# The end of an attention stage in another order, ahead of two mixture layers

## The diff under test

On TensorE, the mix of the last tile but one stands ahead of the turning of the last tile. GpSimd's division of the last tile follows directly on the one before it, and GpSimd no longer rounds the first four weight units; it only computes their remainders. ScalarE rounds the first six units in pairs, the first pair after `take_probT(6)`, two more pairs after `take_x(5)`. In block 0 the sixteen windows begin at units 5 to 55 rather than 5 to 50.

```diff
-ALONE = 4
 for _n in range(len(UNIT_AT)):
-    if _n >= ALONE and _n % 2 == 1 and low_by(_n) == low_by(_n - 1):
+    if HIGHS and _n % 2 == 1 and low_by(_n) == low_by(_n - 1):
         HIGHS[-1] += (_n,)
...
 def window_at(b, v):
-    return 5 + 3 * v if b == 0 else 10 + 46 * v // (BW - 1)
+    return 5 + 50 * v // (BW - 1) if b == 0 else 10 + 46 * v // (BW - 1)
...
# TensorE
-            for u in range(BU):
+            for u in range(BU - 1):
                 turn_prob(u)
                 if u + LEAD < BU:
                     scores(u + LEAD)
                 if u >= 1:
                     mix(u - 1)
+            mix(BU - 2)
+            turn_prob(BU - 1)
             pe.wait_ge(masked, masks(BU - 1))
             hidden(0, 0, 1)
             mix(BU - 1)
...
# GpSimd
-            def weights_alone(n):
-                pool.wait_ge(w_in[n], 16)
-                pool.tensor_copy(wr[:, n, HI, :], wraw[:, n, LO, :]).then_inc(w_hi, 1)
-                pool.wait_ge(w_hi, n + 1)
-                pool.tensor_tensor(wr[:, n, LO, :], wraw[:, n, LO, :], wr[:, n, HI, :].bitcast(F32),
-                                   ALU.subtract).then_inc(w_lo, 1)
...
             normalize(6)
-            weights_alone(0)
             normalize(7)
-            for n in range(1, ALONE):
-                weights_alone(n)
-            weights_low(ALONE, FIRST)
+            weights_low(0, FIRST)
...
# ScalarE
-            highs = [ALONE]
+            highs = [0]
...
             take_probT(BU - 2)
+            weights_high(2)
             take_x(BU - 3)
+            weights_high(6)
             take_probT(BU - 1)
             take_x(BU - 2)
             take_p1(0, 0)
             x_high(act, 0, 6, 0)
             take_x(BU - 1)
-            act.wait_ge(w_hi, ALONE)
-            weights_high(6)
             x_high(act, 0, 5, 1)
```

## The computation

```python
# attention: B, H, S, D = 4, 8, 768, 64; chunks of 32 queries, 16 keys of left and 8 of right context, 8 memory keys
for c in range(nc):
    k_full = np.concatenate([mem_k, k_ctx], axis=2); v_full = ...
    scores = scale * np.matmul(q_c, k_full.transpose(0, 1, 3, 2))
    a = np.exp(scores - np.max(scores, axis=-1, keepdims=True))
    a = a / (np.sum(a, axis=-1, keepdims=True) + 1e-09)
    out[:, :, c_start:c_end] = np.matmul(a, v_full)
# two layers on x of 3072 x 512, with w_in 512 x 2048 and w_out 2048 x 512
h = x @ w_in;  g = h - np.tanh(h);                                   x = g @ w_out
h = x @ w_in;  g = np.maximum(h, 0.0) + alpha * np.minimum(h, 0.0);  out = g @ w_out
```

## Where the time went without the edit

| What | Before |
|---|---|
| Median of three runs | 1086.12 us |
| The profiled execution's own time | 1087.4 us |
| Its span in the profile | 1085.2 us |
| TensorE (PE) busy | 1042.7 us, 96% |
| VectorE (DVE) busy | 851.2 us, 78% |
| ScalarE (ACT) busy | 711.3 us, 66% |
| GpSimd (POOL) busy | 514.5 us, 47% |
| Mean granted TensorE clock | 0.987 of full speed |

### Its profile

One profiled execution on the slowest core, in us unless ns is written; L12 is line 12 of the kernel. 1 busy time (PEld: TensorE's weight loads), 2 busy tenths in 40 slices (PEclk: granted clock), 3 DMA queues, 4 the chain that ended last, 5 costly groups with the idle time before them and its releaser, 6 DMA issues.

```text
span 1085.2 us, 18358 instructions
## 1 busy us (share of the span) xinstructions
PE 1042.7 (96%) x5760; PEld 838.0 (77%) x5760; DVE 851.2 (78%) x1287; ACT 711.3 (66%) x1351; POOL 514.5 (47%) x562
## 2 busy tenths in 40 slices
PE   6879999898999999999999999999899999999998
PEld 5657777776777787888878888866788888888886
DVE  5789888796788887867769588799588789588783
ACT  5665566493656567666677577596477697577763
POOL 5767886008776700589701755202655304655000
PEclk9899999999999999999999999999999999999999
DMA  9936887965867879576776433565433675433663
GB/s 324 312 113 219 245 252 225 287 192 169 281 210 247 269 221 279 159 246 203 239 258 210 156 100 97 183 214 163 155 115 95 219 223 178 156 98 113 194 213 102
DMA packets 191534, 215.16 MB, mean 198 GB/s; under 512 B 19152, under 2 KB 166608, under 8 KB 191440
## 3 DMA queue, kind: packets, MB, share of 16 engines
q1 hardware_dynamic: 191440, 213.99, 63.5%
HBM read 167.78 MB, written 46.14 MB: 197 GB/s over the span
## 4 chain that ended last, share of the span: by engine, by line
PE 77%; DVE 7%; POOL 5%; DMA 4%; SPq 2%; ACT 2%; issue 2%; ACTq 0%; DVEq 0%
PE ps L751 24%; PE ps L753 23%; PE ps L752 23%; POOL wr L1010 3%; PE ps L710 2%; DVE hl L1473 2%; PE ps L733 2%; DMA wraw<-w_scr 1%; DMA qk_sb<-in_qk 1%; PE ps L722 1%; DVE wr L1393 1%; DVE xraw L970 1%; SPq L565 1%; DVE s L1462 1%; POOL prob L984 1%
## 5 line engine op out<-in xcount | busy, mean ns | idle before, releaser
L1010 POOL TENSOR_TENSOR wr<-wraw,wr 128x256 fp32r<-128x256 f32 x380 | 361.0, 978 | 449.5 <-ACT wr L1132 448.0
L1473 DVE TENSOR_TENSOR hl<-s,hl 128x512 fp32r<-128x512 f32 x336 | 234.3, 712 | 65.7 <-ACT hl L1206 64.8
L751 PE MATMUL ps<-xs,wr 128*128 128x512 f32 x672 | 271.1, 403 | 12.1 <-POOL wr L1010 5.5
L751 PE MATMUL ps<-hl,wr 128*128 128x512 f32 x672 | 267.1, 398 | 8.7 <-DVE hl L1473 6.8
L752 PE MATMUL ps<-hl,wr 128*128 128x512 f32 x676 | 265.0, 392 | 0.0
L753 PE MATMUL ps<-xs,wr 128*128 128x512 f32 x672 | 264.1, 393 | 0.0
L753 PE MATMUL ps<-hl,wr 128*128 128x512 f32 x672 | 263.1, 392 | 0.0
L752 PE MATMUL ps<-xs,wr 128*128 128x512 f32 x664 | 260.1, 392 | 0.0
L1132 ACT CAST wr<-wraw 128x512 fp32r<-128x512 f32 (+1 forms) x354 | 206.1, 595 | 74.4 <-DMA wraw<-w_scr 52.4
L1206 ACT CAST hl<-s 128x512 fp32r<-128x512 f32 x336 | 201.3, 621 | 42.0 <-PE ps L753 39.1
L751 PEld LDWEIGHTS ps<-hl,wr 128*128 128x128 f32 x672 | 126.9, 189 | 47.5 <-issue 21.4
(11 more groups left out here) (76 smaller groups left out, 1126.2 us busy)
## 6 DMA issues: line engine op xcount, KB each, us to landing
wraw<-w_scr SPq DMA_DIRECT2D x384, 128.0 KB, 2.7
wraw<-in_w SPq DMA_DIRECT2D x288, 128.0 KB, 2.4
wr<-l_scr SPq DMA_DIRECT2D x192, 128.0 KB, 2.9
quarter<-in_w SPq DMA_DIRECT2D x36, 512.0 KB, 4.4
w_scr<-quarter SPq DMA_DIRECT2D x32, 512.0 KB, 4.3
l_scr<-wr SPq DMA_DIRECT2D x96, 128.0 KB, 2.3
wqk<-in_qk SPq DMA_DIRECT2D x32, 320.0 KB, 3.1
wv<-in_v SPq DMA_DIRECT2D x32, 192.0 KB, 3.6
```

Source lines behind the costliest of these rows:

```text
L751: pe.matmul(ps, w_hi, x_hi_, start=first, stop=False, skip_group_check=True)
L1010: pool.tensor_tensor(wr[:, n % WR, LO, :], wraw[:, n % WR, LO, :], wr[:, n % WR, HI, :].bitcast(F32), ALU.subtract).then_inc(w_lo, 1)
L1473: dve.tensor_tensor(hl[:, m % HR, LO, :], src[:, :], hl[:, m % HR, HI, :].bitcast(F32), ALU.subtract).then_inc(g_lo, 1)
```

## Measured

The edit cost 0.56% of the run time.

The changed kernel takes 1091.93 us, the median of seven runs (1089.61 to 1094.1), against 1086.12 us before (seven runs, 1085.34 to 1089.95). The ratio is 1.0056 with a 95% interval of 1.004 to 1.0071: it is slower by about 6 us. The profiled execution has a span of 1089.8 us, against 1085.2 us.

What follows compares the result with a forecast made beforehand. At the end of the first stage, TensorE was taken as bound by a wait for GpSimd's last division. 1086.1 less 1.06, with an estimated 0.3 us more from the clock, gave 1084.8 us, range 1081.8 to 1087.3.

Steps and rivals of the forecast that it cites:

- 0.3 us for the clock: Whole kernel: an estimated 0.3 us more gained if TensorE's granted clock recovers earlier.
- the term for the new places: Block 0's windows at new places: first three stay, later ones change little; no time entered in the sum.
- moving windows frees nothing there: At 90 to 150 us: TensorE is busy 59.69 of 60 us, so moved windows gain nothing.
- later windows change little: At 195 to 210 us: TensorE idle 1.21 us, DMA share 0.90; little changes, though part of the gain may be lost.
- The way to the other side: Windows' late loads and stores meet full DMA queues; weights wait some 2.5 us, giving 1087.3 us.
- The gain of 1.06 us at the end of the first stage: End of first stage: the mix fills TensorE's idle time, so the last mix starts about 1.06 us earlier.
- all of it moves by that 1.06 us: Behind the last mix: ScalarE's taking of its result and VectorE's sums at 53.71 us come 1.06 us earlier.
- ScalarE's and GpSimd's shifted rounding: ScalarE's three rounding copies, about 0.6 us each, fall into its waits; GpSimd's four copies go away off the path.

## Looking back

### Why the prediction was wrong

The prediction was 1084.8 us: the time before, less 1.06 us for the mix that fills TensorE's idle time, less an estimated 0.3 us for the clock, with nothing for the windows' new places. Slower by over 0.5% had a chance of 0.04. The changed kernel took 1091.93 us.

The main cause of the loss of 5.8 us is the new places of block 0's attention windows, not the new order of the first stage. With the places alone in the kernel before, it took 1093.15 us (ratio 1.0064, 1.0044 to 1.0085); with the new order alone it took 1087.68 us (1.0006, 0.999 to 1.0022). The places act at two spots, and at both through the order of lists.

The first spot is the block's last window, which now stands behind a batch of VectorE's work: VectorE comes to it at 184.35 us, GpSimd idles 5.95 us for its division, and the sums of the last weight job behind it end at 194.65 us. The store of that job and the weight loads behind it then hold block 0's first output copy, which starts 6.4 to 6.8 us after the sums in the traces of all eight kernels. With only VectorE's instructions for that window moved forward, all places kept, the kernel took 1088.27 us (1.0006, 0.9989 to 1.0024). The second spot is the earlier windows, whose divisions stand behind other jobs' sums. With these windows put back as well, the kernel took 1086.02 us (0.9994, 0.9979 to 1.0009). As far as can be told, the two weigh about the same: pairs of runs of the same session put the last three windows' places at 2.3 us (1089.95 against 1087.68 us) and the other windows' at 2.2 us (1088.27 against 1086.02 us), each uncertain by some 2 us.

Point by point:

- The step that failed is the term for the new places, which the sum put at nothing. One half of it was "moving windows frees nothing there", for 90 to 150 us. It was read from 59.69 of 60 us of TensorE busy time, and it is true: nothing was freed. But a full TensorE says only that no time can be won, and the step left out that some divisions on GpSimd were only just in time for it, with 0.16 us of waiting twice. With divisions moved behind job sums, TensorE waited 1.19 and 1.73 us for two of them, and the same 60 us lost 3.7 us to idle TensorE.
- The other half was "later windows change little", for the stretch from 195 us, and it was wrong in the same way. The prediction read TensorE's idle time there and a high DMA share, and asked what the queues carry, not which chain ends there. The chain of waits of before ran through the last weight job from 182 to 195 us, so whatever stood ahead of it on GpSimd was on the path.
- The way to the other side that it named, window traffic running into full queues, cost 2.5 us, 1087.3 us, was the right place with the wrong mechanism. In the changed kernel the DMA share from 180 to 195 us fell from 0.87 to 0.62: the queues ran dry behind a store that waited for GpSimd.
- The gain of 1.06 us at the end of the first stage was sized about right at the last mix: 0.95 us, comparing two traces with the same granted clock (47.02 against 47.97 us). But the step "all of it moves by that 1.06 us" failed behind the mix. VectorE's sums start at 51.89 against 51.94 us in these two traces, since VectorE's own work ahead of them, not the mix, sets their start (3.0 us after ScalarE's copy ended at 48.87). The 0.57 us at the next product fit the sums themselves, which took 2.27 rather than 2.80 us. No gain of the whole can be measured: the interval of the new order alone runs from 1.1 us faster to 2.4 us slower.
- The 0.3 us for the clock isn't borne out. Of the 4.1 us that the last mix gained between the two profiled traces, 3.1 us is seen with the old order too, in a trace whose clock didn't fall there.
- ScalarE's and GpSimd's shifted rounding cost nothing that can be told from zero, as forecast: they are part of the new order, which alone took 1087.68 us against 1086.78 before.

An engine that works its list in order makes a late entry late for all behind it. In the changed kernel ScalarE's copy for window 14 started at 187.04 us only after the exponential of window 15, which it had waited 6.25 us for, though TensorE had finished the turning by 182.6 us. The Trainium skill says of three engines that they work in order, page "TensorE: Matmul & The Clock Gate", section "Architectural detail: the array is 16× 32×32, not 1× 128×128": ScalarE's and VectorE's queues are strict FIFO, and GpSimd's is so per core. The trace agrees.

### What to carry to other kernels

A full engine gives nothing to win, but it can lose much: before work is moved in its stretch, look at how much time each of its inputs has to spare, and at which position in the producers' lists each falls. Follow the chain of waits through the stretch where the move ends, and ask of each engine on it what now stands ahead of the chain's entry. When a wait is taken away and the time stays, as it did when a copy was moved ahead of the exponential that held it up (1091.2 us), look for a second chain with the same late source, and move the source. And before two single traces are compared at one point, compare their granted clocks there.

### What the runs showed of the hardware

The granted clock at one point of the program differs between executions that do the same work there: with the old order of the first stage it was 0.63 from 40 to 50 us in one trace and 1.00 in another, and the last mix came 3.1 us apart. After TensorE's wait of 3.72 us in the changed kernel, products of 512 columns followed each other every 0.43 us until 193.4 us, which is the level of 1.2 GHz, and then every 0.23 us, the level of 2.4 GHz.

GpSimd's and VectorE's durations differed where the two ran side by side: the division of the last tile took 2.45 us before and 1.47 us after, and VectorE's two subtractions of 1024 elements took 1.57 and 2.48 us before, where both overlap the division, and 1.99 and 1.21 us after, where only the first does. The Trainium skill, page "SBUF — State Buffer", section "SBUF: two separate sides", says that VectorE and GpSimd share a pair of ports that one holds for a whole instruction while the other is blocked; for VectorE it names, among others, instructions with two inputs in SBUF, as these are. The trace agrees in that the overlapping subtractions are the longer ones; no run here took the two engines apart.
